# Sink matmuls over 128 rows, inversions in pairs, and the two networks placed inside each branch behind the attention

## What was changed

Three things change. The unused rows 64 to 127 of `v_sink` and `sink_T` are set to zero once at the start by VectorE, and the sink matmuls run over 128 rows in place of 64; the first of them waits for the zeroing. VectorE inverts the row sums of a group in two pairs, the first ahead of `take_after`, the second behind it, and GpSimd waits for each pair by itself. On every compute engine the code of the two networks becomes a function `networks()` that is called inside the branch, once behind the windowed attention and once behind the full one; its text is the same as before, and the code of the networks stands twice in the program.

```diff
+            dve.memset(v_sink[4 * SINKS:, :, :], 0.0).then_inc(sink_zero, 1)
+            dve.memset(sink_T[4 * SINKS:, :, :], 0.0).then_inc(sink_zero, 1)
 
             dve.wait_ge(params_in, 16)
...
                         if sinks and n == 0:
-
+                            if early(ct, g, 2):
+
+                                pe.wait_ge(sink_zero, 2)
                             pe.wait_ge(sink_out, ct * SINK_GROUPS + sinks_before(g) + 1)
...
                                 mm = pe.matmul(banks[D * h:D * h + D, out_bank, column],
-                                               v_sink[0:4 * SINKS, b, P * n + D * h:P * n + D * h + D],
-                                               sink_T[0:4 * SINKS, g % 2, :], start=False, stop=True, skip_group_check=True)
+                                               v_sink[:, b, P * n + D * h:P * n + D * h + D],
+                                               sink_T[:, g % 2, :], start=False, stop=True, skip_group_check=True)
...
                 def period(ct, g, before):
                     for u in range(4 * g, 4 * g + 4):
                         mask_scores(ct, u)
+                    invert(ct, 4 * g, 2)
                     if at := group_at(ct, g, 3, before):
                         take_after(*at)
-                    invert(ct, 4 * g, 4)
+                    invert(ct, 4 * g + 2, 2)
                     if at := group_at(ct, g, 1, before):
                         copy_second(*at)
...
-                        if u % 4 == 0:
-                            pl.wait_ge(den_ready, ct * GROUPS_A + u // 4 + 1)
+                        if u % 2 == 0:
+                            pl.wait_ge(den_ready, ct * (UNITS // 2) + u // 2 + 1)
                         w = width[u // 2 % QT]
                         normalise(window_prob(u, w), u, w)
...
+            def networks():
...
             with pl.If(small == 1):
                 window_attention()
+                networks()
             with pl.Else():
...
                 full_attention()
+                networks()
-
-            def raw_blocks(p):
...
```

More of the change, by code:

```diff
@@ L308, in build @@
         sink_out = sem("sink_out")
+        sink_zero = sem("sink_zero")
         sinks_ready = sem("sinks_ready")
@@ L469, in full_attention, with raw_blocks, make_s1, make_s2 @@
                     add_raw(k, k, k + 1)
+            def networks():
+                def raw_blocks(p):
+                    r = 2 * (p % 2)
+                    return [w_raw[:, r + n, 2 * P * k:2 * P * (k + 1)] for n in range(2) for k in range(2)]
+                def make_s1(p):
+                    for r in (2 * (p % 2), 2 * (p % 2) + 1):
+                        pl.wait_ge(raw_in[r], 16 * ((FIRST + 2 * p) // RAW + 1))
+                    if p >= 2:
+                        pl.wait_ge(w_sum_in, 16 * p)
+                    _, _, a21, a22 = raw_blocks(p)
+                    pl.tensor_tensor(sums_of(p)[:, 0, :], a21, a22, ALU.add).then_inc(w_sum_done, 1)
+                def make_s2(p):
+                    pl.wait_ge(w_sum_done, 4 * p + 1)
+                    a11, _, _, _ = raw_blocks(p)
+                    pl.tensor_tensor(sums_of(p)[:, 1, :], sums_of(p)[:, 0, :], a11, ALU.subtract).then_inc(w_sum_done, 1)
+                def make_s3(p):
+                    a11, _, a21, _ = raw_blocks(p)
+                    pl.tensor_tensor(a21, a11, a21, ALU.subtract).then_inc(w_sum_done, 1)
+                def make_s4(p):
+                    pl.wait_ge(w_sum_done, 4 * p + 2)
+                    _, a12, _, _ = raw_blocks(p)
+                    pl.tensor_tensor(sums_of(p)[:, 2, :], a12, sums_of(p)[:, 1, :], ALU.subtract).then_inc(w_sum_done, 1)
+                def add_tokens(s, name, count):
+                    pl.wait_ge(x_neg_done, count)
+                    source = rows(t_temp(s, name)) if name[0] == "T" else x2_block(s, int(name[1]) - 1, int(name[2]) - 1)
+                    pl.dma_start(rows(x_part(True, s, name)), source, accum_op=ALU.add).then_inc(x_added[s][name], 16)
+                def add_sums(p):
+                    pl.wait_ge(w_neg_done, FIRST + 3 * p + (3 if p < 2 else 1))
+                    if p >= 1:
+                        pl.wait_ge(w_sum_in, 16 * p)
+                    pl.dma_start(sum_cols(w_lo, p % 2), sums_of(p), accum_op=ALU.add).then_inc(w_sum_in, 16)
+                def add_tile(p, n):
+                    r = 2 * (p % 2) + n
+                    pl.wait_ge(w_neg_done, FIRST + 3 * p + n + (1 if p < 2 else 2))
+                    pl.dma_start(w_cols(w_lo, p % 2 * SLOT + n * WC, WC), w_raw[:, r, :], accum_op=ALU.add)\
+                        .then_inc(w_lo_in[r], 16)
+                add_raw(EARLY - 1, (EARLY - 1) % RAW, EARLY)
+                for t in range(NC * MISH):
+                    for f in range(STEPS):
+                        for k, _ in splits(t, f):
+                            add_raw(k % STEPS, k % RAW, (t // NC) * STEPS + k + 1)
+                before_last, last = STEPS * (NC * MISH - 2), STEPS * (NC * MISH - 1)
+                pl.wait_ge(g_done, before_last + 4)
+                make_s1(0)
+                pl.wait_ge(g_done, before_last + 5)
+                make_s2(0)
+                pl.wait_ge(g_done, before_last + 6)
+                make_s3(0)
+                pl.wait_ge(g_done, before_last + 7)
+                make_s4(0)
+                pl.wait_ge(g_done, last)
+                make_s1(1)
+                pl.wait_ge(g_done, last + 1)
+                make_s2(1)
+                pl.wait_ge(g_done, last + 2)
+                make_s3(1)
+                pl.wait_ge(g_done, last + 3)
+                make_s4(1)
+                add_tile(0, 0)
+                add_tile(0, 1)
+                add_tokens(0, "T1", 1)
+                add_sums(0)
+                add_tokens(0, "T2", 2)
+                add_tokens(0, "T3", 3)
+                add_tokens(0, "B22", 4)
+                add_tile(1, 0)
+                add_tile(1, 1)
+                add_sums(1)
+                add_tokens(1, "B21", 5)
+                add_tokens(1, "B22", 6)
+                pl.wait_ge(xc_lo, len(LO_ORDER[0]) + len(LO_ORDER[1]))
+                for p in range(2, PAIRS):
+                    make_s1(p)
+                    make_s2(p)
+                    make_s3(p)
+                    make_s4(p)
+                    add_sums(p)
+                    add_tile(p, 0)
+                    add_tile(p, 1)
@@ L512, in add_tokens @@
[L512 to L523, removed]
@@ L761, in _ @@
                 window_attention()
+                networks()
             with pe.Else():
                 full_attention()
[L765 to L804, removed]
-                                       start=(first and k == 0 and n == 0), stop=(last and k == 1 and n == 2),
-                                       skip_group_check=True)
-                mm.then_inc(prod_done, 1)
@@ L857, in product_4 @@
-            def product_4(p, turn, p2, s):
-                pe.wait_ge(sum_done, 5 * (2 * p + s) + 3)
-                tokens_ready(p, s, "T4")
-                product(BANK_B + s, A22, "T4", p2, s, False, True)
-            def tile_down(p, p2, s, k):
-                it = 2 * p + s
-                bank = (2 * s + k) % 4
-                pe.wait_ge(relu_lo, 4 * it + (3 if k < 3 else 4))
-                if isinstance(it, int) and it == 0 and k < 4:
-                    pe.wait_ge(bank_out, CT * (NC * MISH - 1) + k + 1)
-                else:
-                    if isinstance(it, int) and SUP_TILES * it + k < SUP_TILES + 4:
-                        pe.wait_ge(first_evicted, SUP_TILES * it + k - 3)
-                    else:
-                        pe.wait_ge(evicted, SUP_TILES * it + k - 3 - SUP_TILES)
-                at = TILE_ORDER[k] * P
-                for f in range(2):
-                    for n, (g, w) in enumerate(((g_hi, w_hi), (g_hi, w_lo), (g_lo, w_hi))):
-                        mm = pe.matmul(banks[:, bank, :], g[:, s, f * SUP + at:f * SUP + at + P],
-                                       w_cols(w, p2 * SLOT + DOWN_AT[f], DM),
-                                       start=(f == 0 and n == 0), stop=(f == 1 and n == 2))
-                mm.then_inc(tile_done, 1)
@@ L909, in _ @@
-            product_4(0, FIRST // RAW, 0, 0)
-            for k in range(SUP_TILES):
-                tile_down(0, 0, 0, k)
-            product_1(0, FIRST // RAW, 0, 1)
-            product_6(0, FIRST // RAW, 0, 1)
-            product_5(0, FIRST // RAW, 0, 1)
-            product_2(0, FIRST // RAW, 0, 1)
-            product_7(0, FIRST // RAW, 0, 1)
-            product_3(0, FIRST // RAW, 0, 1)
-            product_4(0, FIRST // RAW, 0, 1)
-            pair_step(1, FIRST // RAW, 1, 0, 0, 0)
-            with pe.Fori(0, PAIRS // 2 - 1) as m:
-                odd, even, next_odd = 2 * m + 1, 2 * m + 2, 2 * m + 3
-                pair_step(odd, m + FIRST // RAW, 1, 1, odd, 1)
-                pair_step(even, m + FIRST // RAW + 1, 0, 0, odd, 1)
```

(222 more changed lines are left out.)

737 lines of the change are left out of this document (332 added, 405 removed).

## What the kernel has to compute

```python
# q, k, v: (2, 8, 768, 64), n_sink = 4, window = 128
scores = (1 / sqrt(64)) * q @ k.T
keep = (pos[None, :] < n_sink) | ((rel >= 0) & (rel < window))
scores = where(keep, scores, -1e9)
a = exp(scores - max(scores)); a = a / (sum(a) + 1e-9)
x = (a @ v)                                  # reshaped to (1536, 512)
h = x @ w_in                                 # (512, 2048)
x = (h * tanh(log1p(exp(h)))) @ w_out        # (2048, 512)
p = probs / (sum(probs) + 1e-9)              # (1536, 4)
out = sum over e of p[:, e] * (max(x @ w1[e], 0) @ w2[e])   # 512 -> 1024 -> 512
```

## The kernel as it stood

| | us |
|---|---|
| time, median of 3 runs | 872.84 (872.68 to 873.44) |
| profiled execution | 873.34, its span 870.8 |
| TensorE busy | 854.7 (98% of the span) |
| VectorE busy | 604.8 (69%) |
| ScalarE busy | 401.5 (46%) |
| GpSimd busy | 169.7 (19%) |
| attention | about 8 to 109 of the span |

### One profiled run, no edit

How to read it: one execution, slowest core, us unless ns; L and a number is a source line. 1 busy time by engine, 2 the same in 40 slices (tenths; PEclk the granted TensorE clock), 3 DMA queues, 4 the chain that set the end, 5 groups by cost and what they waited for, 6 DMA issues and landing times.

```text
span 870.8 us, 13857 instructions
## 1 busy us (share of the span) xinstructions
PE 854.7 (98%) x4512; PEld 728.4 (84%) x4512; DVE 604.8 (69%) x1171; ACT 401.5 (46%) x739; POOL 169.7 (19%) x255
## 2 busy tenths in 40 slices
PE   5999999999999999999999999999999999999998
PEld 3666678888888888889998899988999889998897
DVE  4777769989898999885655655556565565565655
ACT  4888665445864456873243144234324314413410
POOL 3667510000110011231121022022012112202100
PEclk9999999999999999999999999999999999999999
DMA  7454550000780001870452253154045135313303
GB/s 251 128 155 119 148 130 25 1 0 1 170 194 24 0 0 24 169 146 13 103 116 42 73 114 66 48 114 102 24 103 114 37 78 115 63 51 66 66 0 145
DMA packets 25191, 72.71 MB, mean 83 GB/s; under 512 B 4289, under 2 KB 5953, under 8 KB 25153
## 3 DMA queue, kind: packets, MB, share of 16 engines
q0 software_dynamic: 10720, 33.82, 21.5%
q1 hardware_dynamic: 14288, 38.04, 13.1%
q10 hardware_dynamic: 144, 0.39, 0.2%
HBM read 35.28 MB, written 3.15 MB: 44 GB/s over the span
## 4 chain that ended last, share of the span: by engine, by line
PE 89%; ACT 4%; DVE 2%; POOL 2%; issue 1%; DMA 1%; DVEq 0%; ACTq 0%
PE banks L877 30%; PE banks L803 27%; PE banks L774 15%; PE banks L594 14%; ACT pool L963 3%; POOL pool L443 2%; PE banks L648 1%; PE banks L673 1%; PE banks L609 1%; PE banks L679 1%; DMA prm<-params 1%; ACT w_lo L952 0%; ACT w_hi L949 0%; DVE pool L1418 0%; ACT pool L940 0%
## 5 line engine op out<-in xcount | busy, mean ns | idle before, releaser
L1645 DVE SCALAR_TENSOR_TENSOR pool<-banks,p_norm,pool 128x512 f32<-128x512 f32 x180 | 133.6, 749 | 66.6 <-PE banks L877 64.8
L877 PE MATMUL banks<-w_hi,g_lo 128*128 128x512 f32 x384 | 150.6, 392 | 0.0
L877 PE MATMUL banks<-w_lo,g_hi 128*128 128x512 f32 x384 | 150.5, 392 | 0.0
L877 PE MATMUL banks<-w_hi,g_hi 128*128 128x512 f32 x384 | 149.3, 389 | 0.0
L1187 ACT ACTIVATE g_hi<-pool 128x384 fp32r<-128x384 f32 x96 | 50.5, 526 | 190.8 <-DVE pool L1625 139.2
L803 PE MATMUL banks<-x_hi,w_lo 128*128 128x384 f32 x256 | 85.9, 336 | 0.0
L803 PE MATMUL banks<-x_hi,w_hi 128*128 128x384 f32 x256 | 85.9, 335 | 0.0
L803 PE MATMUL banks<-x_lo,w_hi 128*128 128x384 f32 x256 | 85.7, 335 | 0.0
L877 PEld LDWEIGHTS banks<-w_hi,g_lo 128*128 128x128 f32 x384 | 72.1, 188 | 15.2
L877 PEld LDWEIGHTS banks<-w_lo,g_hi 128*128 128x128 f32 x384 | 72.0, 188 | 13.9
L877 PEld LDWEIGHTS banks<-w_hi,g_hi 128*128 128x128 f32 x384 | 72.1, 188 | 13.6
(11 more groups left out here) (134 smaller groups left out, 1732.6 us busy)
## 6 DMA issues: line engine op xcount, KB each, us to landing
w_raw<-weights SPq DMA_DIRECT2D x48, 512.0 KB, 4.2
w_lo<-w_raw POOLq DMA_DIRECT2D x48, 512.0 KB, 5.5
w_lo<-w_sum POOLq DMA_DIRECT2D x15, 384.0 KB, 4.0
pool<-kT SPq DMA_DIRECT2D x8, 400.0 KB, 4.6
pool<-v SPq DMA_DIRECT2D x8, 384.0 KB, 3.1
out<-pool SPq DMA_DIRECT2D x12, 256.0 KB, 2.0
pool<-qT SPq DMA_DIRECT2D x7, 384.0 KB, 3.2
w_lo<-pool POOLq DMA_DIRECT2D x2, 384.0 KB, 4.9
```

The source lines that it names most:

```text
L877: mm = pe.matmul(banks[:, bank, :], g[:, s, f * SUP + at:f * SUP + at + P], w_cols(w, p2 * SLOT + DOWN_AT[f], DM), start=(f == 0 and n == ...
L1645: dve.scalar_tensor_tensor(out=to, in0=d_bank, scalar=share, in1=to, op0=ALU.mult, op1=ALU.add)\
```

## Forecast, written ahead of the run

A VectorE-ScalarE ring was taken to bound the attention, with TensorE the limit later in the networks. Terms 0.5 - 1.3 - 1.0 - 2.3 + 0.5 = -3.6 us, plus a little for GpSimd's start, gave 868.8 us, range 865.8 to 872.0.

## On the chip

Change in run time: -0.26%.

The changed kernel takes 871.03 us (870.31 to 871.87), the kernel before in the same comparison 873.33 us (872.19 to 874.58). The ratio is 0.9974, 95% interval 0.9964 to 0.9984: 2.3 us faster, a quarter of a per cent. The profiled execution took 870.85 us, its span is 869.0 us against 870.8 before. TensorE's granted clock is full in both (0.998 and 1.0).

A forecast was written before the change was run, and what follows sets the result against it.

The forecast's parts named there:

- inversions in pairs: Attention: GpSimd starts about two exponentials sooner, ring keeps its length; second take pushed by 0.1 us, some 0.5 us in all.
- networks inside the branch: Behind the branch: ScalarE's 2.48 us and TensorE's 0.72 us pauses sit at a jump that moves to the end; 2.3 us gained.
- sink matmuls over 128 rows: Attention and tail: no 0.17 us pause at shape changes; mostly slack, but 1.3 us at the copy and about 1 us gained.
- longer jump at the end: End of program: jump past the second copy, made by engines mostly finished, VectorE's beside the last stores; costs 0.5 us.
- the pause behind the branch: Where the networks begin: ScalarE paused 2.48 us, TensorE 0.72 us, for nothing the profile shows, where each jumps over the other branch.
- The forecast's rival: Behind the branch: the pause is a code load that comes in either layout; with the end's loss, 873.5 us; no chance given.
- The rival forecast: End of program: jump past the second copy holds the end up by another 2.5 us; 873.5 us in all; no chance given.
- the tail: Two value groups stand between TensorE's first network matmuls; sink matmuls over 128 rows save about 1 us more there.
- the 1.3 us: Attention: VectorE's wait for TensorE at the copy of the transposes, said to go with sink matmuls over 128 rows.
- On the way back: Attention, TensorE: shape changes back after the sink matmuls were to lose as much pause again as the 5.5 us in 32 places.
- the ring of VectorE and ScalarE: Attention: mask, four exponentials, inversion, copy of transposes, next mask set the period, 3.82 us with hardly a gap; length kept.
- GpSimd's faster start: Tail of the attention: GpSimd starting sooner through inversions in pairs adds "a little" gain to the sum of -3.6 us.

## Afterwards

### Why the prediction was right

The forecast was a gain of about 4 us to 868.8 us, range 865.8 to 872.0, mostly from moving the networks into the branch. The kernel took 871.03 us against 873.33: faster, within the range, by 2.3 us. The main cause was the one named. One step, the inversions in pairs, was wrong and took back much of the rest, another had its size right at the wrong wait, and the end cost twice what was forecast. In us, from single profiles:

| step | forecast | shown |
|---|---|---|
| networks inside the branch | -2.3 | -2.67 |
| sink matmuls over 128 rows | -2.3 | -2.6 |
| inversions in pairs | +0.5 | +1.75 |
| longer jump at the end | +0.5 | +0.97 |

The sum is -2.55 us. The spans differ by -1.80, as the first groups of the attention took 0.8 us longer in one profile than in another of the same attention.

**The main cause: the pause behind the branch is gone.** Before, each engine jumped from the end of the windowed attention over the full one to the networks, and ScalarE stood 2.48 us in front of its first copy of weights. With the networks inside the branch the copy follows at once, 109.06 behind 108.78. The kernel with only the networks moved ran in 0.9971 (0.9960 to 0.9982) of the time of before, as good as the full change's 0.9974, and its time from first network matmul to last eviction fell by 2.67 us, from 769.28 to 766.61. Forecast 2.3 us. ScalarE's 2.48 us is worth more than TensorE's 0.72 because the chain of critical work runs through ScalarE's g_hi and VectorE's g_lo up to 128 us, with TensorE waiting for it at 121 and 128.

The DMA queues bear out that the pause is a load of code: in the kernel before three packets of instruction queues fall between 109 and 112 us; in the full change and in the kernel with only the networks moved there are none. The forecast's rival, that such a load comes in either layout, is ruled out, as the placement alone removed pause and packets.

By the Trainium skill, page Runtime: NRT & Kernel Launch, section Instruction fetch mechanics, instructions are fetched ahead in sequence, and a taken branch to a target outside the loaded window has to wait for a DMA of it. The trace agrees: 2.48 us without work and with instruction packets behind the jump before, neither after.

**The end: right in kind, too small in size.** The forecast put 0.5 us for the jump past the second copy, thinking it hidden behind the last stores. It costs about 1 us: from the last eviction's start to the end of the span 4.17 us instead of 3.20, with six packets on the instruction queues from 855 us on. With the full branch left out, and so a near jump in place of the far one, it is 3.16 us and there are no such packets. The rival forecast, 2.5 us at the end that eat up the gain, did not come.

**The zero rows: the size came about right, by another wait than the one named.** Forecast 2.3 us: 1.3 in the periods, because VectorE waited 1.3 us for TensorE at the copy of the transposes, and 1.0 in the tail. With the inversions left in fours, 128 rows in place of 64 cut the last 16 periods (from the first mask of the eighth of the 24 groups to that of the last) from 60.86 to 59.10 us and the network stage, whose start still has two groups of value products, from 766.61 to about 765.8: 2.6 us. But the 1.3 us were these three waits of the kernel before:

```profile
18.86 0.28 DVE L1414 COPY pool<-banks 64x128 f32<-64x128 f32 x1 [0.60 <-PE banks L651]
...
22.75 0.28 DVE L1414 COPY pool<-banks 64x128 f32<-64x128 f32 x1 [0.44 <-PE banks L651]
...
56.86 0.28 DVE L1414 COPY pool<-banks 64x128 f32<-64x128 f32 x1 [0.22 <-PE banks L651]
```

Only the last lies in the 16 periods that got shorter by 1.76 us, and in the first seven groups one such wait of 0.91 us stands with 128 rows too. What the rows saved is 0.2 us in each of the six groups with a take of 512 columns (a take is VectorE's subtraction that makes `x_lo`), at the first mask, which had waited for TensorE's scores, and smaller amounts in the others. That 1.3 and 1.76 are near each other is luck. The pauses in front of the sink products (5.5 us at 32 loads) are no longer in the list of waits. On the way back, where the forecast had as much again, it was half of that: pauses of TensorE's loads for value products and transposes went from 13.7 us in 57 places to 10.9 in 36. The Trainium skill, page TensorEngine Tiling (Array Packing), section Key Properties, states that a change of tiling mode drains TensorE; the 0.17 us at each change between 64 and 128 rows agrees.

**The inversions in pairs: the step that failed.** The prediction said that the ring of VectorE and ScalarE, 3.82 us from first mask to first mask, keeps its length, that the added inversion fits into VectorE's idle time, and that it costs 0.1 us in some groups, 0.5 us in all. Putting the four inversions back together made the last 16 periods 3.71 us shorter (62.81 to 59.10). In each group with a take of 512 columns the period is 4.17 us with pairs and 3.62 without. The cause: with the first pair inverted early, GpSimd is at work when the second pair's addition of 1e-9 comes, and VectorE's addition is held until GpSimd's current unit, a product of 0.64 us, ends: 0.60 us in place of 0.17. The early start of GpSimd, which was what the split made possible, lengthened the ring that does set the time. When GpSimd was made to wait for both pairs, with VectorE's program unchanged, the addition behind the same take took 0.16 us, such periods fell to about 3.7 us and the 16 periods to 60.68. So the 0.1 us was right for the added inversion itself; the hold was the term left out. With the full branch left out of the program, one such addition came 0.01 us ahead of GpSimd's next unit: it took 0.16 us and its period 3.67 us, next to 4.17 us in the groups around it. The place of the take adds to it: in front of both inversions it makes the hold shorter (0.45 us) and the kernel runs in 0.9943 of before in place of 0.9974.

By the Trainium skill, page SBUF — State Buffer, section SBUF: two separate sides, VectorE in a two-port mode and GpSimd take one port pair in turns, held for a whole instruction, and the other blocks. The trace agrees to 0.03 us: the held additions end at 60.01 and 48.05, GpSimd's units at 59.99 and 48.03. That the addition runs in such a mode is not shown by any run here.

**What the reading of the ring overlooked.** In the period that the forecast was read from, "with hardly a gap" passed over 0.1 us between the end of the copy and the next mask. That mask waited for TensorE's scores: with the zero rows it starts 0.61 us behind the start of the copy instead of 0.81. TensorE and the ring were nearly tied, which is why time saved on TensorE paid where the forecast saw slack.

**Why the loss of the pairs did not show more.** Against the 3.71 us that the pairs cost in the last 16 periods stands an earlier start of the eighth group, which nobody forecast: it starts at 33.20 with pairs and at 35.34 with inversions in fours and otherwise the same code. With 0.2 us lost between the first mask of the last group and the first network matmul (3.02 us with pairs, 2.84 without, where the forecast had 0.4 us of gain from GpSimd's faster start) this makes the 1.75 us of the table. That the total stayed in the range is in part the luck of this gain.

**What stays open.** The 2.1 us of the first seven groups lie in their second and third periods (3.52 and 3.77 us with pairs, 4.56 and 4.86 without). How much of it is the pairs' was not settled: the second period took 3.64 us in one profile and 4.56 in another of the same attention, and with pairs and GpSimd waiting for both the eighth group starts at 34.59. That it is the addition alone that can be held, and not the reciprocal behind it, was seen (0.17 us always) but not tested, as the reciprocal never came first. A few additions of 0.22 to 0.30 us have no GpSimd product beside them; each of them lies beside GpSimd's issue of the transfer into `w_lo` (as at 87.10 before the change, beside the issue from 86.46 to 87.33), and no run here varied that.

### What to carry to other kernels

A branch whose sides meet again can put a far jump in front of all that follows; look for "issue" idle time at the join, and place what follows inside the side that runs, since a jump at the very end costs less (1 us for 2.7 here). Before an operation is moved so that GpSimd starts sooner, see which VectorE instructions then fall beside it: a tiny SBUF-to-SBUF `tensor_scalar` on the limiting ring can be held for one whole GpSimd instruction. And when a ring seems to have no gap, compare the distance of its last two instructions with another group's: in the kernel before, 0.81 us in every third group and 0.60 to 0.64 in the others, from the fourth on, told of a second engine as limit. Last, a VectorE instruction that is held shows in the profile as a longer duration and not as idle time, so compare the shortest and the longest duration of one line.

### What the runs showed of the hardware that was not expected

- An addition over 2 numbers in each of 128 partitions on VectorE took up to 0.66 us in place of 0.17 beside GpSimd products of 272 columns (0.64 us each), and ended 0.02 to 0.03 us behind one of them. VectorE's subtraction with one operand in PSUM, beside the same GpSimd product, took its usual 0.69 us.
- The hold is by single instruction: an addition that came during the first of GpSimd's units got through between the first and the second. One that came 0.01 us ahead of a unit was not held at all (0.16 us).
- With a far jump at the end of the program the wait for the last store's landing was 2.6 to 3.0 us, in place of 1.7 without it.
- Three packets of the instruction queues fell between 109 and 112 us, in the pause behind the branch, and none once the networks stood inside it.
